# GpSimd's three X remainders of each pair in two operations of half the width each

## What was changed

GpSimd's `split_x` makes each remainder in two operations, one for each of the operand's two slices `c` of the contraction (128 partitions x 512 columns each, and x 256 in the last pair), instead of one of 128 x 1024. The semaphore is raised once, by the second. VectorE's `split_x` stays whole.

```diff
             def split_x(pair, o):
                 cols = COLS[pair]
                 pool.wait_ge(*hi_count(pair, o))
-                pool.tensor_tensor(xops[:, o, 1, :, 0:cols], x_source(pair, o),
-                                   xops[:, o, 0, :, 0:cols].bitcast(F32), ALU.subtract).then_inc(op_lo_pool, 1)
+                for c in range(2):
+                    op = pool.tensor_tensor(xops[:, o, 1, c, 0:cols], x_source(pair, o)[:, c, :],
+                                            xops[:, o, 0, c, 0:cols].bitcast(F32), ALU.subtract)
+                op.then_inc(op_lo_pool, 1)
```

## The program it belongs to

```python
def _attn_ref(q, k, v):
    q_s = q - np.max(q, axis=-1, keepdims=True)
    q_s = np.exp(q_s)
    q_s = q_s / (np.sum(q_s, axis=-1, keepdims=True) + 1e-09)
    k_s = k - np.max(k, axis=2, keepdims=True)
    k_s = np.exp(k_s)
    k_s = k_s / (np.sum(k_s, axis=2, keepdims=True) + 1e-09)
    kv = np.einsum('bhsd,bhse->bhde', k_s, v)
    return np.einsum('bhsd,bhde->bhse', q_s, kv)
...
x = attn_out.transpose(0, 2, 1, 3).reshape(4608, 512)
g = x @ w_gate                                  # 512 x 1536
x = (g * (1.0 / (1.0 + np.exp(-g))) * (x @ w_val)) @ w_out
h = np.maximum(np.maximum(x @ w1, x @ w2), x @ w3)   # 512 x 768
out = h @ w_out2
```

## The kernel as it stood

| | |
|---|---|
| median of 3 runs | 1504.08 us (1503.2 to 1505.46) |
| the profiled execution's own time | 1500.6 us |
| its span in the trace | 1498.4 us |
| PE busy | 1464.3 us (98%) |
| DVE busy | 807.6 us (54%) |
| POOL busy | 654.2 us (44%) |
| ACT busy | 539.8 us (36%) |
| granted TensorE clock, mean | 0.998 |
| chain that ended last | PE 86%, DVE 5%, ACT 3%, issue 3%, DMA 2%, POOL 2% |

### Profiler output for the unedited kernel

The page is one execution under the profiler, slowest core; times in us unless marked ns, Lnnn a source line. Parts: engine busy times, 40 slices in busy tenths (PEclk is TensorE's granted clock), DMA queues, the critical chain, the costliest instruction groups (busy, mean ns, idle before and its releaser), DMA issues.

```text
span 1498.4 us, 20608 instructions
## 1 busy us (share of the span) xinstructions
PE 1464.3 (98%) x7002; PEld 1222.7 (82%) x7002; DVE 807.6 (54%) x1308; ACT 539.8 (36%) x964; POOL 654.2 (44%) x519
## 2 busy tenths in 40 slices
PE   7798999999999999999999999999999999999999
PEld 7677778888788888888888888888888888888898
DVE  5556576856867547664464444534533633533444
ACT  4545354534434324332242223444322322322222
POOL 5677655748524234331331242888722313312211
PEclk9999999999999999999999999999999999999999
DMA  8998586765867766746655563486775585475595
GB/s 271 335 348 284 179 301 218 275 239 199 305 210 238 237 204 194 226 131 194 220 180 177 180 207 126 158 327 245 261 254 174 159 280 178 134 246 177 169 329 190
DMA packets 150630, 335.68 MB, mean 224 GB/s; under 512 B 12800, under 2 KB 30208, under 8 KB 142848
## 3 DMA queue, kind: packets, MB, share of 16 engines
q1 hardware_dynamic: 144432, 323.08, 64.3%
q10 hardware_dynamic: 6096, 11.28, 2.3%
HBM read 259.08 MB, written 75.24 MB: 223 GB/s over the span
## 4 chain that ended last, share of the span: by engine, by line
PE 86%; DVE 5%; ACT 3%; issue 3%; DMA 2%; POOL 2%; ACTq 0%; DVEq 0%; POOLq 0%
PE round L1649 13%; PE round L1652 13%; PE round L1651 13%; PE y_bank L1677 8%; PE y_bank L1679 8%; PE y_bank L1678 8%; PE third_bank L1649 5%; PE third_bank L1652 5%; PE third_bank L1651 5%; PE att_bank L1582 2%; ACT xops L1188 1%; PE round L1539 1%; PE round L1540 1%; PE round L1541 1%; DMA q_sb<-q 1%
## 5 line engine op out<-in xcount | busy, mean ns | idle before, releaser
L656 POOL TENSOR_TENSOR h<-hid,h 128x512 fp32r<-128x512 f32 (+1 forms) x156 | 200.7, 1288 | 517.0 <-ACT h L1145 516.9
L1649 PE MATMUL round<-xops,wring 128*128 128x512 f32 (+1 forms) x930 | 356.5, 383 | 3.2 <-DVE c L1377 2.8
L1652 PE MATMUL round<-xops,wring 128*128 128x512 f32 (+1 forms) x930 | 352.9, 379 | 0.0
L1651 PE MATMUL round<-xops,wring 128*128 128x512 f32 (+1 forms) x930 | 352.6, 379 | 0.0
L1442 DVE TENSOR_TENSOR y_sb<-y_sb,y_bank 128x512 f32<-128x512 f32 x232 | 158.5, 684 | 227.6 <-PE y_bank L1679 227.1
L1649 PEld LDWEIGHTS round<-xops,wring 128*128 128x128 f32 x930 | 174.9, 188 | 37.5 <-DVE c L1377 3.2
L1652 PEld LDWEIGHTS round<-xops,wring 128*128 128x128 f32 x930 | 174.9, 188 | 33.4
L1651 PEld LDWEIGHTS round<-xops,wring 128*128 128x128 f32 x930 | 175.0, 188 | 31.7
L1145 ACT ACTIVATE h<-hid 128x512 fp32r<-128x512 f32 (+1 forms) x156 | 95.4, 612 | 203.2 <-DVE hid L1403 125.0
L1677 PE MATMUL y_bank<-h,wout 128*128 128x512 f32 x384 | 151.8, 395 | 0.0
L1679 PE MATMUL y_bank<-h,wout 128*128 128x512 f32 x384 | 149.8, 390 | 0.0
(11 more groups left out here) (198 smaller groups left out, 2549.3 us busy)
## 6 DMA issues: line engine op xcount, KB each, us to landing
wring<-kept SPq DMA_DIRECT2D x216, 512.0 KB, 4.0
wout<-kept_o SPq DMA_DIRECT2D x36, 1024.0 KB, 6.2
wring<-kept SPq DMA_DIRECT2D x108, 256.0 KB, 3.3
stage<-x_dram SPq DMA_DIRECT2D x32, 512.0 KB, 5.9
kept<-wring SPq DMA_DIRECT2D x9, 1792.0 KB, 9.5
kept<-wring SPq DMA_DIRECT2D x12, 1024.0 KB, 6.3
raw<-w_g SPq DMA_DIRECT2D x21, 512.0 KB, 5.6
x_dram<-y_sb SPq DMA_DIRECT2D x36, 256.0 KB, 4.2
```

The costliest lines, as they stand in the source:

```text
L656: pool.tensor_tensor(h[:, t, 1, 0:cols], hid[:, t, 0:cols], h[:, t, 0, 0:cols].bitcast(F32), ALU.subtract).then_inc(h_lo_ready, 1)
L1649: pe.matmul(dst[:, 0:g.cols], hi, x1, start=(i in (1, 5) and c == 0), stop=False, skip_group_check=True)
L1651: pe.matmul(dst[:, 0:g.cols], hi, x2, start=False, stop=False, skip_group_check=True)
L1652: mm = pe.matmul(dst[:, 0:g.cols], lo, x1, start=False, stop=(c == 1), skip_group_check=True)
```

## A guess before measuring

TensorE was taken to bound the kernel; at the first pair 0.7 us less and 0 to 1.2 us more made about 0.2 us less, later pairs nothing: 1503.9 us, between 1502.2 and 1505.8 in 8 of 10 cases.

## On the chip

Run time stayed within half a per cent, down by 0.17%.

The kernel took 1500.24 us (median of 11 runs, 1498.76 to 1502.53) against 1503.58 us of the kernel before in runs beside it (1501.5 to 1505.46). The ratio is 0.9983, with a 95% interval of 0.9975 to 0.9991: faster by 1.3 to 3.8 us. The forecast was 1503.9 us, between 1502.2 and 1505.8.

A forecast was written before the change was run, and what follows sets the result against it.

The forecast's parts named there:

- at later pairs TensorE waits for none of these, so VectorE's earlier turns buy nothing there: Pairs after the first: TensorE awaits none of the remainders VectorE makes earlier, so no gain was expected there.
- The wait for the port: SBUF, VectorE and GpSimd: each waits for the other's whole operation; halves let VectorE in after 1.2 us instead of 2.4.
- The first pair: Only place on the path: 0.7 us less, 0 to 1.2 us more, about 0.2 us less in all.
- 0.7 us less: First pair, 173.8 us: VectorE's h remainder ends about 1 us earlier, removing TensorE's 0.7 us wait for it.
- up to 1.2 us more: First pair, 182.4 us: VectorE enters between halves, the second lands 1.2 us later, TensorE's wait grows 0.2 to 1.4 us.
- The later wait for c: First pair: TensorE's 2.8 us wait for c, behind the delayed half, can swallow most of that delay.
- GpSimd's extra work: GpSimd, 27 remainders: two halves cost 0.18 us more each, 4.9 us in all, off the path except at the first pair.
- The strong case to the slower side: Each pair: VectorE slips between halves, first products wait 1.2 us for remainders, plus 4.9 us extra work: about 1513 us.

## Looking back

### Why the prediction was wrong

**The main cause.** With GpSimd's remainder of X operand 3 in halves, VectorE gets the SBUF port 1.1 us sooner at the last product or maximum of a pair (the one on two SBUF operands, hid and c: 2.29 us before, 1.18 us after), and this frees TensorE 0.45 us sooner at pair 1, where it waited for VectorE's k_max, and 0.35 and 0.33 us sooner at pairs 6 and 7, where it waited for a bank that ScalarE seeds after that maximum. The same operation became as much shorter at pairs 2 to 4, where it bought TensorE nothing. Pair 5 adds 0.38 us in another way: there VectorE's X remainder began 0.13 us ahead of GpSimd's next operation in place of 0.01 us behind it, and took 1.26 us in place of 2.36. The first pair adds 0.26 us. That is 1.77 us in the trace, against a measured gain of 1.3 to 3.8 us (ratio 0.9983, 0.9975 to 0.9991). With operand 3 of pairs 1 to 8 alone in halves the kernel took 1500.95 us beside 1502.81 us and had the steps of pairs 1, 6 and 7 to 0.01 us. With all but that operand in halves it took 1501.34 us, and the steps of pairs 1, 6 and 7 were missing. With the first pair whole and all others in halves it took 1501.11 us beside 1503.29 us, the same ratio as the change (0.9983), and with the first pair alone in halves no difference was shown (0.9994, 0.9985 to 1.0003). With the remainder left whole but put behind that product or maximum, the maximum took 0.68 us and the same three steps were there, with nothing split; a new wait for k_max right behind pair 1 took 0.67 us back, and the time (1502.91 us) showed no gain.

**The step that failed: "at later pairs TensorE waits for none of these, so VectorE's earlier turns buy nothing there".** The forecast took this from the waits of the matmul row, which list none at the starts of pairs 5 to 7. They stand in the row of the weight loads: "PEld round L1649 <- ACT round L1090: 1.5, 3, 0.5". A matmul is recorded as 0.39 us long where the next starts 0.23 us after it, so 0.06 us of gap in the matmul row at pair 6 stood for 0.35 us of lost time. Its weight load had been held for 0.48 us. At pair 1 the matmul row did list a wait of 0.2 us for k_max, and the forecast passed over it, since no X operand is named in it; its cause was the same held operation on hid and c, four VectorE operations earlier. Of the 1.77 us, 1.51 us lie at these four pairs.

**The wait for the port: right, but for one meeting.** The forecast had each of the two engines wait for the other's whole operation, and VectorE get in after a half. It did at h's remainder in the first pair (from 2.48 to 1.37 us) and at the last operation on hid and c of pairs 1 to 4, 6 and 7, and VectorE's busy time fell by 9.0 us with the same number of instructions. By the Trainium skill's page "SBUF — State Buffer", section "SBUF: two separate sides", the pair of ports that VectorE and GpSimd share is an exclusive lock that goes to whichever starts first and is held for its whole instruction; VectorE operations with two SBUF inputs need it, against GpSimd operations that read SBUF. On the length of the wait the trace agrees: the maximum on hid and c took 2.29 us behind a GpSimd operation and 0.68 us with the port free, while the maximum on hid and a PSUM bank took 0.69 us beside a running GpSimd operation. On who comes first it agrees at pair 5, where in each of eight traces the operation that began first, by as little as 0.01 us, was served first. It differs in the first pair: VectorE's remainder began at 178.96 us, and two GpSimd operations that began at 179.64 and 180.89 us went ahead of it.

**The first pair: right in its sum, wrong in its parts.** The forecast was 0.2 us less in all, and 0.26 us was measured. It had expected 0.7 us less, and up to 1.2 us more for a GpSimd remainder whose second half VectorE would delay. The 0.7 us came (0.8 us in the trace). The loss came from the other side. TensorE's wait of 0.2 us for a GpSimd remainder, which the forecast let grow to 1.4 us, was gone. Instead four halves of GpSimd ran back to back for 5.02 us, VectorE's next X remainder stood 3.2 us without a turn, and TensorE waited 1.9 us for it. The later wait for c, 2.8 us before and 1.4 us after, gave 1.3 us of this back.

**GpSimd's extra work: free, as forecast.** 27 more instructions cost GpSimd 7.4 us of busy time, in part waits for VectorE's turns; the forecast had 4.9 us. The strong case to the slower side, that the first products of a pair would wait for a delayed half, did not happen at any later pair: neither the matmul row nor the row of the weight loads lists a wait for a GpSimd remainder after the change. Its 1513 us do not follow from its terms either: eight later pairs at 1.2 us are 9.6 us, 1513.7 us, with none of the 4.9 us of extra work that it names beside them.

**The range.** It was drawn around one pair's sum with the noise of the runs, 1502.2 to 1505.8 us, and gave no room to waits too short for the matmul row. Four steps of 0.33 to 0.45 us were missing from the sum. It also started from 1504.08 us, the median of three runs; the median of eleven was 1503.58.

**What stays open.** The change ran in two sets of runs; its medians lie 2.3 and 3.3 us below those of the kernel before, and the traced steps sum to 1.77 us. Both intervals hold 1.77 us, but by the wider one a part of up to 2 us could hide there. All five kernels with halves anywhere have medians 0.5 to 1.6 us further down than their traced steps say, and the one with nothing split doesn't, so the excess may not be noise alone. The added instructions also move all that follow them in memory, and that was not varied by itself. The clock does not account for the gain: the mean granted clock was 0.996 over 33 runs of the kernel before and over both sets of the change, and among runs at 0.995 the kernel before took 1503.6 us (ten runs) and the change 1500.7 us (nine). In one trace with the first pair whole the granted clock stood at half for 3.4 us behind TensorE's wait of 2.8 us there, which cost 1.6 us. A halved first pair shortens this wait to 1.4 us, but with the first pair whole the kernel kept the full ratio, so no part of the gain was shown to come from the clock. At pair 5 all eight traces agree on the order of the two operations, and no run moved them by itself. Why VectorE was passed over at the first pair wasn't tried.

### What to carry to other kernels

Before an engine's wait is called harmless, look at TensorE's weight loads as well as its matmuls: a gap of 0.5 us at LDWEIGHTS can be 0.35 us of lost time that the matmul row shows as under 0.1 us. Lay the matmuls of two traces with the same order over each other and read the steps of the difference; it found five steps of 0.26 to 0.45 us in runs whose times scatter by 4 us. Where GpSimd and VectorE both work on SBUF, VectorE can have to wait for the rest of the single GpSimd operation, so a wide GpSimd operation in front of a VectorE operation on the way to TensorE is split there, or moved behind it if nothing follows closely, and the others can stay whole. Several halves in a row are no sure gap for VectorE: in the first pair it got none for 3.2 us. And where two operations begin within 0.1 us of each other, a trace of the new kernel has to show which of them goes first.

### What the runs showed of the hardware that was not expected

- The granted clock fell to half (1.2 GHz) for 3.4 us right behind a wait of TensorE of 2.8 us. It happened in one of four traces with this wait and cost 1.6 us, nearly as much as the whole change brings.
- VectorE does not always get the port between two GpSimd operations. It got in between two halves at 1183.4 us (1.18 us in all, of which 0.6 us waiting), but at 179 us it was passed over at two such ends and stood 3.2 us, in each of four traces.
- The steps at pairs 1 and 5 to 7 repeat to about 10 ns from trace to trace: the one at pair 6, 0.35 us, was the same to 1 ns in all five traces in which operand 3 was halved or moved. What scatters between traces is mostly the start of the program: ahead of the first pair the same matmul lay up to 2.5 us apart.
- Which of two operations goes first can hang on 0.01 us: at pair 5 GpSimd's h remainder began 0.01 to 0.03 us ahead of VectorE's X remainder in the four traces in which it went first, and 0.12 to 0.13 us behind it in the four in which it didn't.
